# Scores of a decayed attention from unsplit fp32 operands in every tile

## The chip, the cores and the metric

One Trainium2 chip, one core. The time is device microseconds of one execution; the figure compared is the median of several runs.

## What is computed

The reference has three parts, one after the other:

```python
for t in range(S):                       # attention, state [B, H, D, D]
    cur = np.einsum('bhd,bhe->bhde', u[None] * kt, vt)
    y[:, :, t] = np.einsum('bhd,bhde->bhe', rt, state + cur)
    state = wt[:, :, :, None] * state + np.einsum('bhd,bhe->bhde', kt, vt)
x = y.reshape(B * S, H * D)
h = x @ w_in; solu = h * softmax(h); x = layer_norm(solu) * g_ln @ w_out
out = (sigmoid(x @ w_gate) * (x @ w_val)) @ w_out2
```

There are 4 batches, 8 heads of 48, 768 positions; the first MLP is 384 to 1024 to 384, the second 384 to 1536 to 384. All is fp32.

## The kernel before

**Tiles.** Attention runs in chunks of 128 positions. A tile is one chunk of one batch, 24 tiles in all, four batches to a chunk. Eight heads lie as four pairs: the first head of a pair in partitions 0 to 47, the second in 64 to 111. For a tile, DVE scans the decays twice (lines 739 and 746); POOL multiplies k by the one product (line 462) and r by the other (line 464), in place in rk_sb. TensorE then makes the scores of k against r (`scores`, line 913), DVE masks them (line 724), and TensorE adds state and masked scores into y (lines 966 and 971). POOL makes the part of the own position apart (lines 471, 475 and 444).

**The first MLP runs behind it.** In step n TensorE works on scores and y of tile n, h of tile n - 1 (`w_in_product`), the transposes of the normalised rows of tile n - 2 (`transpose_ln_first` and `_second`, line 875), and blocks of the product with w_mid for two tiles at once: one block in even steps, ahead of h, and two in odd steps, after the state's update (line 980). ACT makes Exp and Square (lines 583 and 596), DVE the maximum, solu and normalise (lines 762, 780 and 697), POOL the power for rstd (line 492).

**The order is written by hand** for each engine as a `step`, called for 4 tiles, a loop of 4 turns of 4 tiles, and 4 tiles. Engines meet by semaphores alone, so an instruction that waits holds up all that follows it on its engine. The order that matters here: ACT in an even step copies an MLP block, then the parts of r and k for tile n + 1, then lnt_hi (line 518), Exp, lnt_hi again, x_hi (line 537), the mean, Square and var_eps (line 599). In an odd step the parts come after the second lnt_hi. The transposes go through one PSUM bank: first half, copy by ACT (lnt_hi), subtraction by DVE (lnt_lo, line 671), then the second half.

**Three passes.** A product of two fp32 matrices is made from a high part (fp32r, a cast) and a low part (what the cast left out) of each: high x high, high x low, low x high (`three_pass`, lines 867 to 870). The scores of tiles 4 to 23 are made so: ACT casts k and r (lines 528 and 531), POOL subtracts (lines 431 and 436), and r lies in a block form with zeros, 2 x 128 columns to a pair, so that one product of 112 rows gives both heads, 12 products a tile. In tiles 0 to 3 the operands are unsplit fp32: one product of 48 rows for each head (line 928), eight a tile, each of them two instructions in the trace. The two heads of a pair lie in different rows of the array and write different PSUM banks. In tiles 21 and 23 the first pair's scores stand ahead of the transposes of x (line 996), the other pairs' behind them (`scores_done_before`).

After the attention the second MLP runs alone, in 6 groups of 512 tokens; the change does not touch it.

Of the kernel before, what the change touches and what calls it, by code (L numbers as in the profile page):

```python
# [25 lines left out]
def attention_and_mlps(nc, rkw, vrk, u, w_in, w_mid, g_ln, w_gate_val, w_out, out):  # L26
    fp32 = mybir.dt.float32
# [65 lines left out]
                blocks.append((j, i, o % 2, c * KD + o // 2, c * 2 + q))  # L93
        return blocks

    def scores_split(n):

        return not isinstance(n, int) or B <= n < TILES

    def state_starts(n):  # L100

        return isinstance(n, int) and n < B
# [6 lines left out]
    with ctx:  # L109
# [32 lines left out]
        q_ready = sem("q_ready")  # L142
        kr_ready = sem("kr_ready")
        k_ready = sem("k_ready")
        r_zeroed = sem("r_zeroed")
        k_hi_ready = sem("k_hi_ready")
        r_hi_ready = sem("r_hi_ready")
        k_lo_ready = sem("k_lo_ready")
        kr_lo_ready = sem("kr_lo_ready")
        r_ready_first = sem("r_ready_first")  # L150
        rk_ready = sem("rk_ready")
        urk_ready = sem("urk_ready")
# [52 lines left out]


        with ExitStack() as ph:
            with ExitStack() as over:
                stage = tensor(over, "stage", [P, KF2 * DM])
            r_hi = tensor(ph, "r_hi", [P, PAIRS, 2, C], fp32r)  # L210
            r_lo = tensor(ph, "r_lo", [P, PAIRS, 2, C], fp32r)
            k_hi = tensor(ph, "k_hi", [P, PAIRS, C], fp32r)
            k_lo = tensor(ph, "k_lo", [P, PAIRS, C], fp32r)
            tensor(ph, "stage_rest", [P, KF2 * DM - 6 * PAIRS * C])
            w_in_hi = tensor(ph, "w_in_hi", [P, KD, FF1], fp32r)
            w_in_lo = tensor(ph, "w_in_lo", [P, KD, FF1], fp32r)
            rk_sb = tensor(ph, "rk_sb", [P, 2, 2, PAIRS, C])
# [192 lines left out]
        def _(pool):  # L410
# [14 lines left out]
                                        gv_hi[:, bass.ds(m, 1), :].bitcast(fp32),  # L425
                                        ALU.subtract).then_inc(gv_split, 1)

            def kr_lo_parts(m, p):
                r, k = (rk_sb[:, p, i, :, :] for i in range(2))
                at_least(pool, k_hi_ready, m - B + 1)  # L430
                nc.gpsimd.tensor_tensor(k_lo[0:ROWS, :, :], k[0:ROWS, :, :], k_hi[0:ROWS, :, :].bitcast(fp32),
                                        ALU.subtract).then_inc(k_lo_ready, 1)
                at_least(pool, r_hi_ready, m - B + 1)
                at_least(pool, k_lo_ready, m - B + 1)
                for h in range(2):
                    last = nc.gpsimd.tensor_tensor(rows(r_lo, h)[:, :, h, :], rows(r, h),
                                                   rows(r_hi, h)[:, :, h, :].bitcast(fp32), ALU.subtract)
                last.then_inc(kr_lo_ready, 1)
                at_least(pool, kr_lo_ready, m - B + 1)

            def make_bonus(m, p):
                at_least(pool, factors_ready, m)
                at_least(pool, xt_done, m - 1)
# [5 lines left out]
            def step(m, b, c):  # L449
                p = b % 2  # L450
                if live(m, 1) and not (isinstance(m, int) and m == TILES):
                    make_bonus(m, p)
                if live(m, 0):
                    at_least(pool, rk_loaded[p], loads_of(b, m, 32))
                    at_least(pool, g_ready, m + 1)
                    if isinstance(m, int) and m < 2:
                        pool.wait_ge(gap_filled[p], 16)
                    r, k = (rk_sb[0:ROWS, p, i, :, :] for i in range(2))
                    if isinstance(m, int) and m == 0:
                        nc.gpsimd.tensor_tensor(k, k, g_sb[0:ROWS, :, 1:C + 1], ALU.mult).then_inc(kr_ready, 1)  # L460
                    else:
                        nc.gpsimd.tensor_tensor(k, k, g_sb[0:ROWS, :, 1:C + 1], ALU.mult).then_inc(k_ready, 1)
                        at_least(pool, q_ready, m + 1)
                        nc.gpsimd.tensor_tensor(r, r, wq_sb[0:ROWS, p, :, 0:C], ALU.mult).then_inc(kr_ready, 1)
                    if isinstance(m, int) and m == 1:
                        split_gv(0)
                    if scores_split(m) and b % 2 == 1:
                        kr_lo_parts(m, p)
                    at_least(pool, vrk_loaded[p], loads_of(b, m, 16))
                    rn, kn = (vrk_sb[:, p, i, :] for i in (1, 2))  # L470
                    nc.gpsimd.tensor_tensor(rn, rn, kn, ALU.mult).then_inc(rk_ready, 1)
                    if isinstance(m, int) and m == 0:
                        pool.wait_ge(u_loaded, 16)
                    at_least(pool, rk_ready, m + 1)
                    nc.gpsimd.tensor_tensor(rn, rn, u_sb[:, :], ALU.mult).then_inc(urk_ready, 1)
                    if isinstance(m, int) and m == 1:
                        pool.wait_ge(w_in_lo_made, KD)
                        nc.gpsimd.memset(r_hi[:, :, :, :].bitcast(fp32), 0.0).then_inc(r_zeroed, 1)
                        nc.gpsimd.memset(r_lo[:, :, :, :].bitcast(fp32), 0.0).then_inc(r_zeroed, 1)
                    if scores_split(m) and b % 2 == 0:  # L480
                        kr_lo_parts(m, p)
                    if isinstance(m, int) and 1 <= m < 3:
                        split_gv(m)
                if isinstance(m, int) and m == 3:
                    for k in range(KF1 // 2):
                        pool.wait_ge(w_mid_hi_made[0], k + 1)
                        pool.wait_ge(w_mid_scaled, k + 1)
                        nc.gpsimd.tensor_tensor(w_mid_lo[:, k, :], w_mid_raw(k), w_mid_hi[:, k, :].bitcast(fp32),
                                                ALU.subtract).then_inc(w_mid_lo_made[0], 1)
                if live(m, 2):  # L490
                    at_least(pool, var_ready, m - 1)
                    nc.gpsimd.tensor_tensor(rstd[:, :], var_eps[:, :], minus_half[:, :],
                                            ALU.pow).then_inc(rstd_ready, 1)
                if live(m, 0) and not (isinstance(m, int) and m < 3):
                    split_gv(m)
# [11 lines left out]
        def _(act):  # L507
# [6 lines left out]
            def lnt_hi_part(n, b, c, q):  # L514
                at_least(act, lnt_done, 2 * n - 3 + q)
                if q == 0 and b % 2 == 0:
                    at_least(act, mlp1_done, c * (2 * KD) + KD * ((b - 2) // 2))
                nc.scalar.copy(lnt_hi[:, q * (KF1 // 2):(q + 1) * (KF1 // 2), b % 2, :],
                               lnt_ps[:, :].rearrange("p (k t) -> p k t", t=P)).then_inc(lnt_hi_ready, 1)

            def kr_hi_parts(m, p):
                r, k = (rk_sb[:, p, i, :, :] for i in range(2))
                if isinstance(m, int) and m == B:
                    act.wait_ge(r_zeroed, 2)
                    act.wait_ge(w_mid_lo_made[0], KF1 // 2)
                at_least(act, k_ready, m)
                at_least(act, scores_done, m)
                nc.scalar.copy(k_hi[0:ROWS, :, :], k[0:ROWS, :, :]).then_inc(k_hi_ready, 1)
                at_least(act, kr_ready, m + 1)
                for h in range(2):  # L530
                    last = nc.scalar.copy(rows(r_hi, h)[:, :, h, :], rows(r, h))
                last.then_inc(r_hi_ready, 1)

            def x_hi_part(n):
                at_least(act, xt_done, n + 1)
# [17 lines left out]
            def step(n, b, c):  # L553
# [16 lines left out]
                blocks = mlp1_blocks(b, c)  # L570
                if b % 2 == 0:
                    keep_mlp1(blocks)
                    if not isinstance(n, int) or scores_split(n + 1):
                        kr_hi_parts(n + 1, 1)
                if live(n, 2):
                    lnt_hi_part(n, b, c, 0)
                if live(n, 1):
# [6 lines left out]
                                         accum_out=exp_sum[:, :]).then_inc(exp_done, 1)  # L584
                if live(n, 2):
                    lnt_hi_part(n, b, c, 1)
                if b % 2 == 1 and (not isinstance(n, int) or scores_split(n + 1)):
                    kr_hi_parts(n + 1, 0)
                x_hi_first = b % 2 == 0 or isinstance(n, int) and n == 1
                if live(n, 0) and x_hi_first:  # L590
                    x_hi_part(n)
# [265 lines left out]
        def _(pe):  # L857
# [54 lines left out]

            def scores(n, b, a0, a1):
                r, k = (rk_sb[:, b % 2, i, :, :] for i in range(2))
                if scores_split(n):
                    at_least(pe, kr_lo_ready, n - B + 1)
                else:
                    pe.wait_ge(kr_ready, n + 1)
                if isinstance(n, int) and n == 0:
                    pe.wait_ge(r_ready_first, 1)  # L920
                at_least(pe, scores_kept, n)
                for a in range(a0, a1):
                    if scores_split(n):
                        c0 = a % 2 * 2 * C
                        last = three_pass(scores_ps[a // 2][:, c0:c0 + 2 * C], k_hi[0:ROWS, a, :], k_lo[0:ROWS, a, :],
                                          r_hi[0:ROWS, a, :, :], r_lo[0:ROWS, a, :, :], True, True)
                    for h in range(0 if scores_split(n) else 2):
                        last = nc.tensor.matmul(scores_ps[h][:, a * C:(a + 1) * C], rows(k, h)[:, a, :],
                                                rows(r, h)[:, a, :], start=True, stop=True)
                if a1 == PAIRS:  # L930
# [5 lines left out]
            def step(n, b, c):  # L936
# [22 lines left out]
                if live(n, 0):  # L959
# [4 lines left out]
                    for a in range(PAIRS):  # L964
# [2 lines left out]
                                             state[0:ROWS, b, a, :], start=True, stop=False, skip_group_check=True)  # L967
                        for h in range(2):
                            c0 = (2 * a + h) * D
                            bank, s0 = (a // 2, (a % 2 * 2 + h) * C) if scores_split(n) else (h, a * C)  # L970
                            last = nc.tensor.matmul(y_ps[:, c0:c0 + D], scores_sb[:, bank, s0:s0 + C],
                                                    v_p[:, c0:c0 + D], start=state_starts(n),
                                                    stop=state_starts(n) or h == 1, skip_group_check=True)
                    last.then_inc(y_done, 1)
# [153 lines left out]
```

## Time and profile before

| | |
|---|---|
| median of 3 runs | 889.86 us (889.63 to 891.77) |
| span of the profiled execution | 891.3 us |
| PE busy | 846.1 us (95%) |
| DVE busy | 436.3 us (49%) |
| ACT busy | 282.5 us (32%) |
| POOL busy | 272.3 us (31%) |
| mean granted TensorE clock | 0.964 |

The profiled execution is one execution; its span is from the first to the last instruction. The split tiles lie between about 63 and 410 us. Idle time of an engine counts only where the engine that sets the end waits for it.

### The profile page before, as it was taken

The page shows a single profiled execution, that of the slowest core. Times are in us where ns is not written, and L with a number is a line of the kernel's source. Part 1 is how long each engine was busy: PE and PEld are TensorE (multiplying, and loading weights), DVE is VectorE, ACT ScalarE, POOL GpSimd, SP SyncE. Part 2 cuts the span into 40 slices and gives each one's busy share as a digit, 9 for nine tenths or more (in the row PEclk, how much of TensorE's full clock was granted, in tenths as well). Part 3 has the DMA queues.
Part 4 walks back from the last instruction along what each step waited for, and adds up shares of the span by engine and source line. Part 5 has one row for each costly group of instructions (what it writes and reads, how often), then busy time and mean ns, then how long its engine had stood idle before and what let it go on. Part 6 is the DMA issues. An engine that isn't in the chain of part 4 may idle for free.

```text
span 891.3 us, 13025 instructions
## 1 busy us (share of the span) xinstructions
PE 846.1 (95%) x4886; PEld 762.9 (86%) x4886; DVE 436.3 (49%) x775; ACT 282.5 (32%) x525; POOL 272.3 (31%) x267
## 2 busy tenths in 40 slices
PE   6879889999898998998999999999999999999998
PEld 6769879888798898888898888888888888888887
DVE  7985785776867858775413222222222322222122
ACT  2444334433443344334413222122222212212122
POOL 3776666755766657563200000000000000000000
PEclk9789999898999989999999999999999999999999
DMA  8423242242322422421311000110100100001001
GB/s 262 142 63 90 76 120 79 68 122 60 95 84 74 124 79 68 137 81 42 118 54 36 1 35 1 36 36 1 36 0 35 35 0 35 0 0 36 1 1 36
DMA packets 34290, 53.49 MB, mean 60 GB/s; under 512 B 3504, under 2 KB 26160, under 8 KB 34256
## 3 DMA queue, kind: packets, MB, share of 16 engines
q1 hardware_dynamic: 34256, 53.04, 20.1%
q8 instruction: 22, 0.36, 0.2%
q14 instruction: 12, 0.10, 0.0%
HBM read 43.59 MB, written 9.44 MB: 59 GB/s over the span
## 4 chain that ended last, share of the span: by engine, by line
PE 68%; DVE 14%; issue 6%; POOL 4%; DMA 3%; ACT 3%; SPq 2%; DVEq 0%; ACTq 0%; POOLq 0%
PE out_ps L870 6%; PE out_ps L868 6%; PE gate_ps L869 6%; PE gate_ps L870 6%; PE out_ps L869 6%; PE gate_ps L868 6%; PE val_ps L868 6%; PE val_ps L870 6%; PE val_ps L869 5%; DVE g_sb L739 3%; DVE wq_sb L746 3%; PE mlp_ps L868 2%; PE mlp_ps L869 2%; PE mlp_ps L870 2%; DMA wq_sb<-in_rkw 2%
## 5 line engine op out<-in xcount | busy, mean ns | idle before, releaser
L825 DVE TENSOR_TENSOR prod<-gate,val_ps 128x512 f32<-128x512 f32 x71 | 48.8, 688 | 256.5 <-ACT gate L624 256.5
L624 ACT ACTIVATE gate<-gate_ps 128x512 f32<-128x512 f32 x71 | 42.6, 600 | 275.9 <-PE val_ps L870 275.9
L870 PE MATMUL out_ps<-wo_hi,prod_lo 128*128 128x384 f32 x288 | 97.1, 337 | 0.0
L868 PE MATMUL out_ps<-wo_hi,prod_hi 128*128 128x384 f32 x288 | 97.0, 337 | 0.0
L869 PE MATMUL out_ps<-wo_lo,prod_hi 128*128 128x384 f32 x288 | 96.7, 336 | 0.0
L870 PE MATMUL gate_ps<-y_hi,gv_lo 128*128 128x512 f32 (+1 forms) x219 | 86.0, 393 | 0.0
L869 PE MATMUL gate_ps<-y_lo,gv_hi 128*128 128x512 f32 (+1 forms) x219 | 85.8, 392 | 0.0
L868 PE MATMUL val_ps<-y_hi,gv_hi 128*128 128x512 f32 (+1 forms) x219 | 84.7, 387 | 0.0
L868 PE MATMUL gate_ps<-y_hi,gv_hi 128*128 128x512 f32 (+1 forms) x219 | 84.7, 387 | 0.0
L870 PE MATMUL val_ps<-y_hi,gv_lo 128*128 128x512 f32 (+1 forms) x219 | 84.6, 386 | 0.0
L869 PE MATMUL val_ps<-y_lo,gv_hi 128*128 128x512 f32 (+1 forms) x219 | 84.6, 386 | 0.0
L829 DVE TENSOR_TENSOR prod_lo<-prod,prod_hi 128x512 fp32r<-128x512 f32 x71 | 49.2, 692 | 68.4 <-ACT prod_hi L635 68.3
L868 PE MATMUL h_ps<-w_in_hi,x_hi 128*128 128x512 f32 x144 | 59.0, 409 | 5.7 <-ACT h_ps L596 4.9
L868 PE MATMUL mlp_ps<-lnt_hi,w_mid_hi 128*128 128x256 f32 x192 | 62.4, 325 | 0.0
L869 PE MATMUL mlp_ps<-lnt_lo,w_mid_hi 128*128 128x256 f32 x192 | 59.6, 310 | 0.0
L870 PE MATMUL mlp_ps<-lnt_hi,w_mid_lo 128*128 128x256 f32 x192 | 59.3, 309 | 0.0
L635 ACT CAST prod_hi<-prod 128x512 fp32r<-128x512 f32 x71 | 44.3, 625 | 47.2 <-DVE prod L825 44.9
L746 DVE TENSOR_TENSOR_SCAN wq_sb<-wq_sb,ones 112x127 f32<-112x127 f32 x96 | 58.3, 667 | 0.9
L869 PE MATMUL h_ps<-w_in_lo,x_hi 128*128 128x512 f32 x144 | 57.4, 399 | 0.0
L870 PE MATMUL h_ps<-w_in_hi,x_lo 128*128 128x512 f32 x144 | 57.4, 399 | 0.0
L875 PE MATMUL lnt_ps<-ident,work 128*128 128x128 f32 x192 | 33.2, 300 | 24.8 <-DVE lnt_lo L671 23.7
L868 PEld LDWEIGHTS out_ps<-wo_hi,prod_hi 128*128 128x128 f32 x288 | 54.1, 188 | 2.7
(119 smaller groups left out, 1913.5 us busy)
## 6 DMA issues: line engine op xcount, KB each, us to landing
vrk_sb<-in_vrk SPq DMA_DIRECT2D x24, 576.0 KB, 5.3
rk_sb<-in_rkw SPq DMA_DIRECT2D x48, 192.0 KB, 3.4
wq_sb<-in_rkw SPq DMA_DIRECT2D x48, 96.0 KB, 2.3
gv_raw<-in_w_gate_val SPq DMA_DIRECT2D x24, 192.0 KB, 2.8
y_scratch<-yt_sb SPq DMA_DIRECT2D x36, 128.0 KB, 1.7
y_raw<-y_scratch SPq DMA_DIRECT2D x6, 768.0 KB, 4.3
out<-out_sb SPq DMA_DIRECT2D x5, 768.0 KB, 3.6
wo_raw<-in_w_out SPq DMA_DIRECT2D x1, 2304.0 KB, 8.7
```

The source lines that it names most:

```text
L624: nc.scalar.activation(gate[:, i, :], gate_ps[i][:, :], ACT.Sigmoid).then_inc(gate_ready, 1)
L635: nc.scalar.copy(prod_hi[i][:, :], prod[:, i, :]).then_inc(prod_hi_ready, 1)
L739: last = nc.vector.tensor_tensor_scan(g_sb[0:ROWS, a, C - 1::-1], wq[:, a, C:0:-1], one.to_broadcast([ROWS, C]), 1.0, ALU.mult, ALU.mult)
L746: last = nc.vector.tensor_tensor_scan(wq[:, a, 1:C], wq[:, a, 1:C], one.to_broadcast([ROWS, C - 1]), wq[:, a, 0:1], ALU.mult, ALU.mult)
L825: nc.vector.tensor_tensor(prod[:, i, :], gate[:, i, :], val_ps[i][:, :], ALU.mult).then_inc(prod_ready, 1)
L829: nc.vector.tensor_tensor(prod_lo[i][:, :], prod[:, i, :], prod_hi[i][:, :].bitcast(fp32), ALU.subtract).then_inc(prod_lo_ready, 1)
L868: nc.tensor.matmul(out_ap, hi, w_hi, start=first, stop=False)
L869: nc.tensor.matmul(out_ap, hi, w_lo, start=False, stop=False)
L870: return nc.tensor.matmul(out_ap, lo, w_hi, start=False, stop=last)
L875: last = nc.tensor.transpose(lnt_ps[:, j * P:(j + 1) * P], solus[b % 2][:, k * P:(k + 1) * P], ident[:, :])
```

## The change

The scores of all 24 tiles are made as those of tiles 0 to 3. The casts of k and r on ACT, the subtractions on POOL, their four tensors with two clearings, and five semaphores are gone; scores wait for POOL's product (kr_ready) in every tile. In the masked product for y the scores are read bank by head in all tiles. The staging tensor, whose place the four tensors took over after the load of the weights, keeps its place. In step 1 POOL's split of the gate weights follows the bonus products directly.

```diff
             def step(m, b, c):
...
-                    if scores_split(m) and b % 2 == 1:
-                        kr_lo_parts(m, p)
                     at_least(pool, vrk_loaded[p], loads_of(b, m, 16))
...
                     if isinstance(m, int) and m == 1:
-                        pool.wait_ge(w_in_lo_made, KD)
-                        nc.gpsimd.memset(r_hi[:, :, :, :].bitcast(fp32), 0.0).then_inc(r_zeroed, 1)
-                        nc.gpsimd.memset(r_lo[:, :, :, :].bitcast(fp32), 0.0).then_inc(r_zeroed, 1)
-                    if scores_split(m) and b % 2 == 0:
-                        kr_lo_parts(m, p)
-                    if isinstance(m, int) and 1 <= m < 3:
+                        split_gv(m)
+                    if isinstance(m, int) and m == 2:
                         split_gv(m)
...
-            def kr_hi_parts(m, p):
-                r, k = (rk_sb[:, p, i, :, :] for i in range(2))
...
                 if b % 2 == 0:
                     keep_mlp1(blocks)
-                    if not isinstance(n, int) or scores_split(n + 1):
-                        kr_hi_parts(n + 1, 1)
...
-                if b % 2 == 1 and (not isinstance(n, int) or scores_split(n + 1)):
-                    kr_hi_parts(n + 1, 0)
...
             def scores(n, b, a0, a1):
                 r, k = (rk_sb[:, b % 2, i, :, :] for i in range(2))
-                if scores_split(n):
-                    at_least(pe, kr_lo_ready, n - B + 1)
-                else:
-                    pe.wait_ge(kr_ready, n + 1)
+                at_least(pe, kr_ready, n + 1)
...
                 for a in range(a0, a1):
-                    if scores_split(n):
-                        c0 = a % 2 * 2 * C
-                        last = three_pass(scores_ps[a // 2][:, c0:c0 + 2 * C], k_hi[0:ROWS, a, :], k_lo[0:ROWS, a, :],
-                                          r_hi[0:ROWS, a, :, :], r_lo[0:ROWS, a, :, :], True, True)
-                    for h in range(0 if scores_split(n) else 2):
+                    for h in range(2):
                         last = nc.tensor.matmul(scores_ps[h][:, a * C:(a + 1) * C], rows(k, h)[:, a, :],
                                                 rows(r, h)[:, a, :], start=True, stop=True)
...
-                            bank, s0 = (a // 2, (a % 2 * 2 + h) * C) if scores_split(n) else (h, a * C)
-                            last = nc.tensor.matmul(y_ps[:, c0:c0 + D], scores_sb[:, bank, s0:s0 + C],
+                            last = nc.tensor.matmul(y_ps[:, c0:c0 + D], scores_sb[:, h, a * C:(a + 1) * C],
```

## Rows read from the trace of the kernel before

**Rows 1.** Two stretches: length, busy PE, PEld, DVE, ACT, POOL; clock, DMA.

```profile
0.00:410.00 410.00, 368.00 (x2486) 339.58 (x2487) 304.08 (x579) 163.88 (x323) 266.45 (x263) 0.92 0.35 100
410.00:891.30 481.30, 478.08 (x2401) 423.32 (x2399) 132.21 (x197) 118.63 (x202) 5.81 (x5) 1.00 0.08 26
```

**Rows 2.** Waits of the whole span: us in total, times, longest.

```profile
PEld lnt_ps L875 <- DVE lnt_lo L671: 26.1, 20, 3.1
...
ACT r_hi L531 <- POOL rk_sb L464: 11.0, 10, 1.7
```

**Rows 3.** Timeline, 111 to 119.2 us, an even tile: start, length, instruction, idle before.

```profile
113.64 2.56 DVE L746 TENSOR_TENSOR_SCAN wq_sb<-wq_sb,ones 112x127 f32<-112x127 f32 x4
114.36 1.19 POOL L462 TENSOR_TENSOR rk_sb<-rk_sb,g_sb 112x512 f32<-112x512 f32 x1 [4.92 <-DMA rk_sb<-in_rkw]
115.58 0.62 ACT L528 CAST k_hi<-rk_sb 112x512 fp32r<-112x512 f32 x1 [2.47 <-POOL rk_sb L462]
...
116.75 0.60 PE L875 MATMUL lnt_ps<-ident,work 128*128 128x128 f32 x4
...
116.94 1.23 DVE L762 TENSOR_REDUCE neg_max<-h_ps 128x1 f32<-128x1024 f32 x1 [0.75 <-PE h_ps L870]
...
117.49 1.25 ACT L531 CAST r_hi<-rk_sb 48x512 fp32r<-48x512 f32 x2 [1.29 <-POOL rk_sb L464]
...
118.77 0.59 ACT L518 CAST lnt_hi<-lnt_ps 128x512 fp32r<-128x512 f32 x1
```

**Rows 4.** Timeline, 119 to 125.5 us, the same tile's end.

```profile
119.38 1.12 ACT L583 ACTIVATE work<-h_ps,neg_max 128x1024 f32<-128x1024 f32 x1
...
119.39 0.57 PE L971 MATMUL y_ps<-vrk_sb,scores_sb 128*128 128x48 f32 x4
...
120.13 0.66 PE L875 MATMUL lnt_ps<-ident,work 128*128 128x128 f32 x4 [0.17 <-DVE lnt_lo L671]
...
120.89 0.56 DVE L679 TENSOR_TENSOR y_sb<-y_ps,y_sb 128x384 f32<-128x384 f32 x1
...
121.50 0.55 PE L996 MATMUL y_ps<-ident,y_sb 128*128 128x128 f32 x3
...
122.08 0.48 ACT L537 CAST x_hi<-y_ps 128x384 fp32r<-128x384 f32 x1 [0.67 <-PE y_ps L996]
...
123.32 0.60 PE L948 MATMUL kt_ps<-ident,rk_sb 112*128 112x112 f32 x4
...
124.19 0.20 ACT L599 ACTIVATE var_eps<-sq_sum 128x1 f32<-128x1 f32 x1
...
124.30 0.47 PE L868 MATMUL h_ps<-w_in_hi,x_hi 128*128 128x512 f32 x1 [0.38 <-ACT h_ps L596]
...
124.47 0.86 POOL L492 TENSOR_TENSOR rstd<-var_eps,minus_half 128x1 f32<-128x1 f32 x1 [0.86 <-ACT var_eps L599]
...
125.36 0.97 DVE L697 TENSOR_SCALAR work<-work,neg_mean,rstd 128x1024 f32<-128x1024 f32 x1
```

**Rows 5.** The stretch from y's last product to the second transposes, odd tile.

```profile
131.79:133.64 1.85, 0.00 (x1) 0.00 (x1) 1.80 (x3) 0.54 (x1) 1.69 (x2) 1.00 0.00 0
```

**Rows 6.** PE's timeline, 50.5 to 52.3 us: tile 3, unsplit scores.

```profile
50.58 0.49 PE L996 MATMUL y_ps<-ident,y_sb 128*128 128x128 f32 x3
51.00 1.16 PE L928 MATMUL scores_ps<-rk_sb 48*128 48x128 f32 x16
52.26 0.32 PE L948 MATMUL kt_ps<-ident,rk_sb 112*128 112x112 f32 x1
```

**Rows 7.** POOL's timeline, 197 to 198.5 us.

```profile
197.41 0.55 POOL L492 TENSOR_TENSOR rstd<-var_eps,minus_half 128x1 f32<-128x1 f32 x1 [1.96 <-ACT var_eps L599]
```

**Rows 8.** From y's end to normalise, ten even tiles: the longest, and the sum.

```profile
191.31:197.99 6.68, 5.94 (x34) 5.65 (x35) 5.41 (x12) 4.19 (x9) 4.51 (x6) 0.74 0.26 72
...
sum 57.59, PE 46.83 PEld 41.95 DVE 49.30 ACT 39.29 POOL 45.38; mean PE 4.68 PEld 4.19 DVE 4.93 ACT 3.93 POOL 4.54
```

**Rows 9.** Two neighbouring pairs of tiles, from an odd tile's second transposes on.

```profile
277.72:312.38 34.66, 32.22 (x227) 29.91 (x227) 26.04 (x50) 14.52 (x30) 23.31 (x23) 0.94 0.32 91
...
312.38:348.56 36.18, 33.48 (x227) 31.17 (x227) 25.80 (x50) 14.58 (x30) 23.16 (x23) 0.92 0.31 87
```

## What is predicted

> **What bounds the kernel now.** I read the stretches first: up to 410 us TensorE is busy 368.0 of 410 us, after it 478.1 of 481.3 [rows 1]. The second stretch has no scores and nothing to give, so the whole answer lies in the 42 us of gaps in the first, and in TensorE's own work there. The waits come next: PE's largest is for DVE's lnt_lo, and behind that DVE stands ACT, which itself waits for POOL before it casts r [rows 2]. A loop turn has two even and two odd tiles; I read one pair, 98.93 to 133.64 us, as a type.
>
> **The even tile.** DVE's scans of q end at 116.20 (113.64 + 2.56), POOL's r product follows, and ACT, in program order, casts k (115.58), waits, casts r in 1.25 us (117.49), and only then copies lnt_hi (118.77) [rows 3]. That copy wants only the transposes that PE had done at 117.35 (116.75 + 0.60) [rows 3]. So lnt_lo and the Exp (119.38) come about 1.5 us late; PE's second transposes sit until 120.13, and DVE's y_sb addition starts at 120.89 though y's last product ended at 119.96 (119.39 + 0.57) [rows 4]. From there one chain runs without a pause: y_sb, solu, the state, x_lo, lnt_lo, factors, and normalise at 125.36 [rows 4].
>
> **The odd tile.** Behind normalise DVE does mask, scans, maximum and lnt_lo on end, while PE, through with y, waits 1.85 us for that lnt_lo [rows 5]. The time of a pair is therefore set by the DVE chain from y_sb(even) to lnt_lo(odd), then by PE from there back to y(even). What starts normalise earlier by x starts the next pair earlier by x.
>
> **What goes.** ACT loses the two kinds of cast, 0.62 + 1.25 us a tile [rows 3]; POOL loses three subtractions a tile, and its two products for the bonus, which stood behind them in odd tiles, move forward. No DMA is moved; on SP the load of the next gate weights waits for POOL's split, which comes no later.
> In the even tile the copy then follows its transposes at about 117.4, and lnt_lo follows the maximum, which ends at 118.17 [rows 3]: ready near 118.9, while PE is in y until 119.96. PE's wait of 0.17 us goes, and with it the 0.16 us by which the next product normally overlaps the reported end (three transposes take 0.49 us [rows 6], so they start 0.11 apart at 0.27 each). The Exp follows the maximum too, ends near 119.5, and y_sb can start as y ends.
> What is late next: after y's end (call it 0) the second transposes start at -0.16. x_hi starts 1.95 us after them (122.08 - 120.13), as PE's order is kept. From x_hi's start to the end of var_eps is 2.31 us (124.39 - 122.08, ACT in order: x_hi, mean, Square, var_eps). POOL's rstd starts 0.08 later and takes 0.55 us where it meets nothing on DVE [rows 7]; normalise follows 0.03 later. Sum: -0.16 + 1.95 + 2.31 + 0.08 + 0.55 + 0.03 = **4.76 us**. DVE's own route is shorter: 4.47 (125.36 - 120.89) and the few hundredths by which y_sb follows y. If rstd meets DVE as at 124.47, where it took 0.86, it is 5.07.
> In the ten pairs with split scores the distance from y's end to normalise is 57.59 us in all, from about 5.4 up to 6.68 [rows 8]. With 4.76 each, 57.6 - 47.6 = **10.0 us** go; with 5.07, 6.9. The tiles 21 and 23, whose first scores stand ahead of the transposes of x, also lose a wait for POOL; it lies inside these distances.
>
> **TensorE's own part.** From the transposes of x to those of k a split tile takes 1.82 us (121.50 to 123.32) [rows 4], tile 3 with unsplit scores 1.68 (50.58 to 52.26), where the end is a wait for DVE's state [rows 6]. So 0.14 us less, at full clock; more if the state is early. For the scores of odd tiles PE then waits for Square anyway (0.38 us of it shows before 124.30 in the chain of h [rows 4]), so it gains nothing; in even ones nothing waits between lnt_lo and y, and it counts: 10 x 0.15 = **1.5 us**. Bounds: 0 if the entry from a 256-column product costs more than the one after a transpose, 2.5 if leaving is cheaper than tile 3 shows.
> Sixteen records take 1.16 us there [rows 6] although each fp32 product is two of them. The Trainium skill (FP8 and Floating Point Precision, TensorE Precision Notes) counts four passes for true fp32; twelve fp32r products become, column by column, a third more work by that. Taken alone it would make the ten even tiles some 0.5 us longer each, an estimate, and the whole gain 5 us instead of 11.5. The trace of tile 3 does not agree for two row tiles. The skill's page TensorEngine Tiling (Key Properties) says that a change of tiling mode drains the engine; tile 3's stretch holds such an entry and perhaps all of the exit.
>
> The two clearings of r_hi and r_lo on POOL in tile 1 go as well. Behind them POOL's split and DVE's scans got in each other's way; they will do so somewhat earlier instead. I take 0; one such product of POOL, 1.2 us long [rows 3], bounds it either way.
>
> **The clock.** Each long wait of the odd tile is followed by a stretch at 1.2 GHz. Most pairs have a mean clock near 0.95, four have 0.92 or less; a neighbouring two differ by 36.18 - 34.66 = 1.5 us [rows 9]. The one at 191.31 fell in an even tile (clock 0.74 over 6.68 us [rows 8]), after a wait that goes. If the four long stretches become short ones, 6 us more go; if four short ones become long, 6 come back. As an even wait that fed one goes and the odd wait gets no longer, I take 2.5 us.
>
> **Sum.** 10.0 + 1.5 + 2.5 = 14 us. The profiled execution has a span of 891.3 us; the median of the three runs is 889.86, 1.4 lower than that span, and I take the difference from the median: **876 us**.
>
> **Rivals.**
> A, the forecast, 870 to 881 us: 0.72.
> B, half of it: the maximum is not free to go at 116.9 but is held by the scans, because the load of the decays comes late. lnt_lo then stays late in even tiles and only part of the 10 us is had. For: the scans end only 0.74 us before the maximum starts [rows 3]. Against: the slack up to y's end is about as much again. 3 to 7 us gained, some 885 us: 0.15.
> C, the fp32 products do not run two at a time in the loop: sixteen in a row at 0.11 us, as the transposes of tile 3 follow each other [rows 6], are 1.76 us and an entry, some 0.5 us a tile more than now, 5 us over even tiles; the ACT part stays. About 884 us: 0.03.
> D, the change does not do what it says for the end: normalise or the odd lnt_lo is held by something that I take as covered (POOL's gate split, the load of q). Within 0.3% (2.7 us, about what a measurement of this kernel can tell from no change), 889 us: 0.06.
> E, slower: the scores now end sooner and use fewer rows of the array, the gap before h in the even tile's wake grows from 0.4 to about 0.7 us, and the clock falls there as it did at 191.31. By that row a fall costs 6.68 - 5.4 = 1.3 us on the way to normalise, and where it goes on into the odd wait's own low stretch up to 1.5 more, as between the two pairs of [rows 9]: 1.3 to 2.8 us a pair, 13 to 28 in ten, against the 11.5 gained. At 2.3 a pair it is 901 us. It decides from about 1.2 us a pair on, so it must happen in nearly all of them. Against: tile 3 had the same order at full speed, sixteen records in 1.16 us [rows 6]. 0.04.
>
> **How the numbers follow.** The likeliest is A, 876. The range takes A with its bounds (6.9 + 0 up to 10 + 2.5 + 6) and B's better half: 870 to 884; left out are B's rest, D and E, and a little of A's far end. Faster by over 0.3%: A, B and C, 0.90; within: 0.06; slower: 0.04.
>
> **What would show it.** Right: ACT's copy of lnt_hi in even tiles ends before the maximum does; PE's waits for lnt_lo are ten, not twenty; y_sb starts within 0.1 us of y's end; normalise 4.7 to 5.1 us after it; PE still waits some 1.6 us in odd tiles; the stretch from transposes of x to those of k is about 1.7 us; after the first stage nothing differs. Wrong: the maximum starts on the scans; k's transposes come later than now; the granted clock falls at h of odd tiles; normalise waits for anything but rstd.

## The result, and the profile after

The changed kernel takes 868.9 us (median of 4 runs, 867.3 to 871.96), beside 890.4 for the kernel before on the same chip (4 runs, 889.63 to 891.77): the ratio is 0.977 [0.974, 0.980], a gain of 21.5 us where 14 were forecast. The value lies 1.1 us below the low end of the range.

The profiled execution took 867.3 us, its span is 865.6. First the page of the kernel after, busy time by engine:

```profile
PE 825.0 (95%) x4966; PEld 738.7 (85%) x4966; DVE 431.5 (50%) x775; ACT 246.2 (28%) x465; POOL 194.2 (22%) x205
```

Then two stretches of it, cut where the attention and the first MLP end (length, busy PE, PEld, DVE, ACT, POOL; clock, DMA):

```profile
0.00:384.30 384.30, 346.84 (x2566) 315.41 (x2567) 299.16 (x579) 127.93 (x263) 188.26 (x201) 0.96 0.37 107
384.30:865.60 481.30, 478.15 (x2402) 423.34 (x2400) 132.34 (x197) 118.30 (x202) 5.90 (x5) 1.00 0.08 25
```

Against [rows 1] the second stretch is the same 481.3 us. All 25.7 us between the two profiled executions (891.3 - 865.6) lie in the first. Its gaps on PE fell from 42.0 us (410 - 368.0) to 37.5 (384.3 - 346.8) only; PE's own busy time there fell by 21 us, and the granted clock rose from 0.92 to 0.96. A reader who looks at the gaps alone finds less than a fifth of the gain.

The waits of the kernel after, total, times, longest:

```profile
PEld lnt_ps L824 <- DVE lnt_lo L620: 19.7, 10, 3.2
```

Twenty such waits in [rows 2] have become ten: those of the odd tiles. The even tile that answers to [rows 3, 4] shows why. This is the timeline of the kernel after, 112 to 121 us:

```profile
112.65 0.60 PE L824 MATMUL lnt_ps<-ident,work 128*128 128x128 f32 x4
112.85 1.23 DVE L711 TENSOR_REDUCE neg_max<-h_ps 128x1 f32<-128x1024 f32 x1 [0.51 <-PE h_ps L819]
113.29 0.59 ACT L484 CAST lnt_hi<-lnt_ps 128x512 fp32r<-128x512 f32 x1 [4.27 <-PE lnt_ps L824]
114.19 1.12 ACT L534 ACTIVATE work<-h_ps,neg_max 128x1024 f32<-128x1024 f32 x1 [0.32 <-DVE neg_max L711]
115.29 0.57 PE L912 MATMUL y_ps<-vrk_sb,scores_sb 128*128 128x48 f32 x4
115.70 0.62 PE L824 MATMUL lnt_ps<-ident,work 128*128 128x128 f32 x4
115.90 0.56 DVE L628 TENSOR_TENSOR y_sb<-y_ps,y_sb 128x384 f32<-128x384 f32 x1
116.93 0.49 PE L937 MATMUL y_ps<-ident,y_sb 128*128 128x128 f32 x3
117.35 1.16 PE L870 MATMUL scores_ps<-rk_sb 48*128 48x128 f32 x16
117.46 0.48 ACT L490 CAST x_hi<-y_ps 128x384 fp32r<-128x384 f32 x1 [0.51 <-PE y_ps L937]
117.83 0.21 ACT L543 ACTIVATE neg_mean<-solu_sum 128x1 f32<-128x1 f32 x1
118.44 0.60 PE L890 MATMUL kt_ps<-ident,rk_sb 112*128 112x112 f32 x4
119.34 0.20 ACT L548 ACTIVATE var_eps<-sq_sum 128x1 f32<-128x1 f32 x1
119.45 0.47 PE L817 MATMUL h_ps<-w_in_hi,x_hi 128*128 128x512 f32 x1 [0.41 <-ACT h_ps L545]
119.62 0.72 POOL L458 TENSOR_TENSOR rstd<-var_eps,minus_half 128x1 f32<-128x1 f32 x1 [3.98 <-ACT var_eps L548]
119.86 0.55 DVE L641 TENSOR_REDUCE factors<-vrk_sb 128x8 f32<-128x384 f32 x1
120.38 0.97 DVE L646 TENSOR_SCALAR work<-work,neg_mean,rstd 128x1024 f32<-128x1024 f32 x1
```

ACT copies lnt_hi at 113.29, 0.04 after its transposes; the copy ends at 113.88, before the maximum does (114.08). The second transposes start 0.16 before y's reported end (115.86), y_sb 0.04 after it, normalise 4.52 after it. DVE goes from factors to normalise without idle time; rstd is ready a little earlier, at 120.34. From the transposes of x to those of k it is 1.51 us (116.93 to 118.44), where [rows 4] has 1.82.

The same distance from y's end to normalise in all ten pairs of the kernel after, as [rows 8] had it: one of the first eight, tile 21's pair, and the sum.

```profile
115.86:120.38 4.52, 4.11 (x40) 3.50 (x39) 4.43 (x9) 3.08 (x7) 0.76 (x2) 1.00 0.36 101
...
347.83:352.03 4.20, 2.98 (x27) 2.25 (x25) 3.84 (x8) 2.66 (x6) 0.59 (x2) 1.00 0.70 166
...
sum 44.56, PE 38.82 PEld 32.49 DVE 43.21 ACT 29.98 POOL 8.35; mean PE 3.88 PEld 3.25 DVE 4.32 ACT 3.00 POOL 0.83
```

That is 57.59 - 44.56 = 13.0 us. The other half of a pair, from the odd tile's second transposes to the end of y in the next even tile, has no gap on PE at all. First the kernel before, two of ten pairs and the sum; then the kernel after:

```profile
62.86:85.20 22.34, 22.34 (x149) 21.36 (x149) 11.71 (x25) 9.57 (x20) 13.35 (x13) 0.86 0.29 81
98.93:119.96 21.03, 21.02 (x149) 20.04 (x149) 13.48 (x25) 9.69 (x20) 13.39 (x13) 0.92 0.29 85
...
sum 213.46, PE 213.44 PEld 203.59 DVE 125.61 ACT 92.50 POOL 131.98; mean PE 21.34 PEld 20.36 DVE 12.56 ACT 9.25 POOL 13.20
```

```profile
128.67:149.44 20.77, 20.77 (x155) 19.65 (x156) 12.90 (x27) 6.72 (x15) 9.16 (x10) 0.92 0.29 85
162.26:181.53 19.27, 19.27 (x155) 18.15 (x156) 13.12 (x27) 6.66 (x15) 9.20 (x10) 1.00 0.30 92
...
sum 202.25, PE 202.23 PEld 190.88 DVE 127.06 ACT 66.03 POOL 92.06; mean PE 20.22 PEld 19.09 DVE 12.71 ACT 6.60 POOL 9.21
```

Another 11.2 us (213.46 - 202.25). The kernel before has none of these stretches at full clock: its clocks are 0.86, 0.87, or 0.91 to 0.93. After, three have 1.00, and such a one is 1.5 us shorter than its neighbours at 0.92. The rest of a pair, from normalise to the odd tile's transposes, is 81.3 us in all in both kernels. So the ten pairs, 352.3 us before (62.86 to 415.19) and 328.1 after (61.43 to 389.57), gave 24.2 us (13.0 + 11.2); the last 1.4 lie ahead of them, in the first four tiles. The profiled execution of the kernel after is the fastest of its four, with the highest mean clock (0.982; the others 0.973 to 0.978), which is one reason why these 25.7 us are more than the 21.5 of the medians.

### The profile page after: what moved, and what is told of

It reads as the page before. It is cut to its first block, busy times and chain, and to the rows that moved or that the text cites. A ratio compares the mean times of both kernels' runs of the same rounds, so it can differ in the third digit from the quotient of the medians.

```text
span 865.6 us, 12982 instructions
## 1 busy us (share of the span) xinstructions
PE 825.0 (95%) x4966; PEld 738.7 (85%) x4966; DVE 431.5 (50%) x775; ACT 246.2 (28%) x465; POOL 194.2 (22%) x205
## 4 chain that ended last, share of the span: by engine, by line
PE 79%; DVE 13%; issue 4%; POOL 2%; ACT 0%; DMA 0%; DVEq 0%; SPq 0%; POOLq 0%
PE out_ps L819 6%; PE out_ps L817 6%; PE gate_ps L818 6%; PE gate_ps L819 6%; PE out_ps L818 6%; PE gate_ps L817 6%; PE val_ps L819 6%; PE val_ps L817 6%; PE val_ps L818 6%; PE mlp_ps L817 3%; PE mlp_ps L818 3%; PE mlp_ps L819 3%; DVE g_sb L688 3%; DVE wq_sb L695 2%; PE y_ps L912 2%
## 5 line engine op out<-in xcount | busy, mean ns | idle before, releaser
L817 PE MATMUL mlp_ps<-lnt_hi,w_mid_hi 128*128 128x256 f32 x192 | 60.4, 315 | 0.0
L484 ACT CAST lnt_hi<-lnt_ps 128x512 fp32r<-128x512 f32 x48 | 28.1, 586 | 111.2 <-PE lnt_ps L824 110.6
L818 PE MATMUL mlp_ps<-lnt_lo,w_mid_hi 128*128 128x256 f32 x192 | 57.8, 301 | 0.0
```

Source lines behind the costliest of these rows:

```text
L817: nc.tensor.matmul(out_ap, hi, w_hi, start=first, stop=False)
L818: nc.tensor.matmul(out_ap, hi, w_lo, start=False, stop=False)
```

## Experiments

The theory was that ACT's casts, by their place in front of lnt_hi, held the even tile, and that the rest came from shorter scores and from the clock. The rivals were: POOL's subtractions, ACT's busy time as such, and the order alone without the new scores. Ratios are against the kernel before on the same chip; in the groups of runs its median was 887.6 to 890.8 us, and medians of different groups compare no more closely than that. No kernel here leaves out work of the reference; several add work that nobody reads.

**1. The casts put back, unread** (`spare_casts`). The kernel after, with ACT's casts of k and r at their old place and with their old waits; the scores don't read them.

```diff
+            def spare_casts(m, p):
...
+                nc.scalar.copy(k_hi[0:ROWS, :, :], k[0:ROWS, :, :])
+                at_least(act, kr_ready, m + 1)
+                for h in range(2):
+                    last = nc.scalar.copy(rows(r_hi, h)[:, :, h, :], rows(r, h))
...
                     keep_mlp1(blocks)
+                    if split_then:
+                        spare_casts(n + 1, 1)
```

> The changed kernel, with ACT's casts of k and r put back at their old places and with their old waits, into tensors that nothing reads; the scores stay unsplit. Theory 'order' (the casts stood ahead of lnt_hi and Exp in even tiles and held DVE's chain): normalise is back at about 5.4 us or more after the end of y, PE waits for lnt_lo in even tiles again, and 13 us of work come back, more with the clock: 882 to 889 us. Theory 'products' (TensorE's shorter scores made the gain): within 2 us of the changed kernel, 869.

Measured: 891.12 us, ratio 1.001 [0.998, 1.004]. The whole gain is gone. Waits, and the sum from y's end to normalise:

```profile
PEld lnt_ps L850 <- DVE lnt_lo L646: 27.2, 20, 3.1
```

```profile
sum 60.03, PE 46.73 PEld 38.60 DVE 51.22 ACT 42.17 POOL 9.37; mean PE 4.67 PEld 3.86 DVE 5.12 ACT 4.22 POOL 0.94
```

All twenty waits are back, and the distances are 2.4 us longer in all than before the change. A shorter PE and a relieved POOL together are worth nothing while the casts stand there.

**2. The same casts, placed behind** (`spare_behind`): in even tiles after lnt_hi and Exp.

```diff
                                          accum_out=exp_sum[:, :]).then_inc(exp_done, 1)
+                if b % 2 == 0 and split_then:
+                    spare_casts(n + 1, 1)
                 if live(n, 2):
                     lnt_hi_part(n, b, c, 1)
```

> The changed kernel with unread casts of k and r on ACT, as many as in the kernel before, but in even tiles behind lnt_hi and Exp; scores unsplit, so nobody waits for the casts. If their place did the harm, normalise comes 4.5 to 5 us after the end of y and the time is 868 to 873 us. If ACT's busy time did it, 880 to 890, as with the casts in their old place (891).

Measured: 872.34 us, ratio 0.980 [0.977, 0.984]. PE's waits for lnt_lo are ten again (16.7 us), and in the tile that was read normalise comes 4.58 us after y's end (116.98 to 121.56). The same instructions cost some 22 us in one place and some 3 in the other. ACT's busy time was not the matter, but what stood behind the casts.

**3. POOL's subtractions put back, unread** (`spare_pool`), at their old places.

```diff
+                nc.gpsimd.tensor_tensor(k_lo[0:ROWS, :, :], k[0:ROWS, :, :], k[0:ROWS, :, :],
+                                        ALU.subtract).then_inc(spare_k_done, 1)
...
+                for h in range(2):
+                    last = nc.gpsimd.tensor_tensor(rows(r_lo, h)[:, :, h, :], rows(r, h), rows(r, h), ALU.subtract)
```

> The changed kernel, with POOL's three subtractions a tile put back at their old places, into tensors that nothing reads; ACT has no casts. Theory 'order': POOL's time is free, normalise stays at 4.5 us after the end of y, and the time within 2 us of 869. Rival 'POOL' (the subtractions, or the bonus products behind them, were what held the chain): 878 to 885 us.

Measured: 870.7 us, ratio 0.978 [0.975, 0.981]. POOL's part is free within what can be told.

**4. The order alone** (`split_behind`): the kernel before, split scores kept, with the casts of even tiles behind lnt_hi and Exp, and POOL's subtractions behind the bonus products.

```diff
                     keep_mlp1(blocks)
-                    if not isinstance(n, int) or scores_split(n + 1):
-                        kr_hi_parts(n + 1, 1)
...
                                          accum_out=exp_sum[:, :]).then_inc(exp_done, 1)
+                if b % 2 == 0 and (not isinstance(n, int) or scores_split(n + 1)):
+                    kr_hi_parts(n + 1, 1)
+                    r_hi_parts(n + 1, 1)
```

> The kernel before, with split scores, but in even tiles ACT casts k and r behind lnt_hi and Exp, and POOL subtracts behind the bonus products. All of the computation is kept. Theory 'order': normalise comes 4.6 to 5 us after the end of y in place of 5.4 to 6.7, PE's even waits for lnt_lo go, 9 to 12 us are gained without any change of the scores, and some more by the clock: 866 to 880 us. The scores of odd tiles come some 2 us later, which the odd wait takes up. Theory 'products': no gain, 888 to 891 us.

Measured: 889.7 us, ratio 0.999 [0.997, 1.001]: a miss. The even tile did what was expected (y_sb 0.04 and normalise 5.0 us after y's end), and nothing was gained. The timeline, 120 to 127 us, shows where it went:

```profile
121.47 0.49 PE L999 MATMUL y_ps<-ident,y_sb 128*128 128x128 f32 x3
...
121.97 2.58 POOL L436 TENSOR_TENSOR r_lo<-rk_sb,r_hi 48x512 fp32r<-48x512 f32 x2
...
124.61 0.39 PE L871 MATMUL scores_ps<-r_hi,k_hi 112*128 112x256 f32 x1 [2.64 <-POOL r_lo L436]
...
126.84 0.77 PE L871 MATMUL h_ps<-w_in_hi,x_hi 128*128 128x512 f32 x1
```

With the casts late, r_lo is late, and the scores of the odd tile wait 2.64 us for it. All ten do (28.6 us of PE's waits). The odd tile's own wait for lnt_lo is gone in exchange, and a pair still takes 34.4 us. The wait has moved from the transposes to the scores. So the gain needs both: ACT's place freed and scores that wait neither for the casts nor for r_lo. Of the versions run, only those with unsplit scores have both; no other order of the split scores was tried. The wait also brings the low clock: from 126.84 to 130.00 the granted clock is 0.59, and the first h product shows 0.77 us, where it is 0.47 in the kernel after. That was the mechanism of rival E, in another place.

**5. The scores head by head** (`by_head`): the kernel after with four products of the first heads, then four of the second.

```diff
-                for a in range(a0, a1):
-                    for h in range(2):
+                for h in range(2):
+                    for a in range(a0, a1):
```

> The changed kernel with the scores in another order: four products of the first heads, then four of the second, so that neighbours use the same rows of the array. If the two row tiles run beside each other only in alternation, sixteen records take 1.7 us in place of 0.9, of which the ten even tiles feel all and the odd ones little: 875 to 880 us. If the order does not matter (the products are cheap by themselves), 869 as the changed kernel.

Measured: 879.0 us, ratio 0.988 [0.985, 0.991]. The timeline, 120 to 123 us:

```profile
120.26 0.49 PE L937 MATMUL y_ps<-ident,y_sb 128*128 128x128 f32 x3
120.68 1.71 PE L870 MATMUL scores_ps<-rk_sb 48*128 48x128 f32 x16
122.32 0.60 PE L890 MATMUL kt_ps<-ident,rk_sb 112*128 112x112 f32 x4
```

The sixteen records take 1.71 us instead of 1.16, and the stretch to the transposes of k is 2.06 us instead of 1.51. That is rival C's sixteen in a row, for which it reckoned 1.76 us. From transposes to transposes the split takes 1.82 us [rows 4], the unsplit scores 0.24 more head by head and 0.31 less in alternation, so against the kernel before C's price is 0.24 us a tile and not 0.5. The expectation's 0.9 us for the alternation is 1.16 in [rows 6] too. Alternating products change both the rows of the array and the PSUM bank; which of the two makes the difference is not shown.
The Trainium skill counts four passes for true fp32 (FP8 and Floating Point Precision, TensorE Precision Notes), from which the prediction's estimate was 0.5 us more a tile. The trace bears out the sign for one tile at a time, at half the size. The Trainium skill also says that different tiles can load and multiply in parallel (TensorEngine Tiling (Array Packing), Key Properties); 1.16 against 1.71 us agrees with it, for products that alternate.

**6. The odd wait filled, after** (`fill_after`): the kernel after, with seven products into a bank that is overwritten later, between y and the second transposes of odd tiles, where PE waits 1.7 us anyway.

```diff
                     last.then_inc(y_done, 1)
+                if b % 2 == 1 and blocks and not (isinstance(n, int) and n == TILES - 1):
+                    at_least(pe, yt_kept, blocks[0][1])
+                    for _ in range(7):
+                        nc.tensor.matmul(mlp1_ps[:, 0:HALF], w_in_hi[:, 0, 0:P], w_in_hi[:, 0, 0:HALF],
+                                         start=True, stop=True)
```

> The changed kernel with seven products of 512 columns (1.6 us at full clock) on TensorE into a bank that is free, in the wait of each odd tile between y and the second transposes; nothing reads them. Theory 'order' counts 13 us of the gain as work, 2.3 as shorter scores and about 9 as fewer stretches at 1.2 GHz. If these stretches come from the odd waits, they go: each of the seven left costs 1.5 us, so 857 to 860 us, with pairs of 32.1 us throughout. If the clock falls for another cause, or the fillers hold the transposes up, 869 or more.

Measured: 856.85 us, ratio 0.965 [0.960, 0.969], mean clock 0.993. The fillers, and then the ten pairs in one stretch and two neighbouring pairs:

```profile
123.34 1.86 PE L919 MATMUL mlp_ps<-w_in_hi 128*128 128x512 f32 x7
125.22 0.66 PE L824 MATMUL lnt_ps<-ident,work 128*128 128x128 f32 x4
```

```profile
61.04:378.41 317.37, 311.43 (x2363) 280.52 (x2364) 249.26 (x487) 107.32 (x228) 152.53 (x158) 1.00 0.34 98
93.14:125.22 32.08, 31.65 (x241) 28.54 (x242) 24.83 (x50) 10.86 (x24) 15.57 (x17) 1.00 0.35 99
125.22:157.29 32.07, 31.65 (x242) 28.53 (x242) 24.82 (x50) 10.90 (x24) 15.69 (x17) 1.00 0.35 99
```

The second transposes still come 1.7 us after y, since lnt_lo sets them, so the fillers cost nothing. But the clock stays at 2.4 GHz through all ten pairs, and each of the first eight is as short as the shortest of these in the kernel after (32.07). This version beats both kernels, the one after by 12 us in the medians (ratio 0.965 against 0.977).

**7. The odd wait filled, before** (`fill_before`): the same lines in the kernel before.

> The kernel before with the same seven products in the odd waits. If the stretches at 1.2 GHz come from the waits: four long ones at about 3 us and six short ones at 1.5 go, up to 20 us: 870 to 875 us, and the distance to the changed kernel with fillers is then the work alone, about 15 us. If stretches stay because of the even waits, 875 to 885. If the clock was no part of it, 890.

Measured: 872.29 us, ratio 0.982 [0.978, 0.986], clock 0.990. The ten pairs in one stretch, the sum from y's end to normalise, and that from the odd tile's transposes to the end of y:

```profile
61.10:393.20 332.10, 320.66 (x2283) 292.42 (x2284) 245.04 (x487) 142.80 (x288) 229.35 (x218) 0.99 0.33 93
```

```profile
sum 56.70, PE 46.66 PEld 41.47 DVE 49.07 ACT 39.13 POOL 45.72; mean PE 4.67 PEld 4.15 DVE 4.91 ACT 3.91 POOL 4.57
```

```profile
sum 193.50, PE 193.48 PEld 183.42 DVE 118.06 ACT 91.66 POOL 132.99; mean PE 19.35 PEld 18.34 DVE 11.81 ACT 9.17 POOL 13.30
```

With the odd waits filled in both kernels, the change is worth 872.29 - 856.85 = 15.4 us: its gain without nearly all of the clock's part. In `fill_after` the same two sums are:

```profile
sum 44.52, PE 38.78 PEld 32.44 DVE 43.15 ACT 29.97 POOL 8.36; mean PE 3.88 PEld 3.24 DVE 4.32 ACT 3.00 POOL 0.84
```

```profile
sum 191.52, PE 191.49 PEld 180.12 DVE 128.20 ACT 65.33 POOL 93.54; mean PE 19.15 PEld 18.01 DVE 12.82 ACT 6.53 POOL 9.35
```

So the chain of the even tile is worth 12.2 us (56.70 - 44.52) and the scores 2.0 (193.50 - 191.52). Up to 0.7 of the 12.2 is still clock: in the last pair of number 7 the granted clock is 0.75 over the 6.00 us from y's end to normalise (380.05 to 386.05), where the pair before it takes 5.27.

**8. Casts and fillers together** (`fill_casts`): number 1 with the lines of number 6.

> The changed kernel with the fillers in the odd waits and with unread casts in their old place. With the clock held, its distance to the changed kernel with fillers (856.85) is the work that the casts' place costs, 13 us by the profile, and its distance to the kernel before with fillers (872.29) is what shorter scores give, 2.3 us: 870 us. If the scores were worth more than that, 865 or less; if nothing, 872.

Measured: 876.09 us, ratio 0.985 [0.982, 0.987]: a miss, slower than number 7, which has the longer scores. In the waits, first number 7, then this one:

```profile
DVE g_sb L739 <- DMA wq_sb<-in_rkw: 16.2, 11, 2.0
```

```profile
DVE g_sb L714 <- DMA wq_sb<-in_rkw: 20.7, 11, 2.5
```

TensorE is again 2.0 us shorter up to y (191.53 against 193.50), but the distance to normalise is 2.8 longer (59.48 against 56.70). With the casts in place the even tile hangs on the load of the decays, the scans, POOL's product and the casts. That load is issued behind the state's update of the odd tile, and comes no earlier when the scores are short; DVE only waits 4.5 us more for it. This is read from the two traces; no run tried it alone. So the 2.0 us for the scores hold only with the chain freed, as in number 1. The 2.8 hold one even tile of 6.99 us at a granted clock of 0.76. The rest of the 4.4 us between the two profiled executions is a start 1.7 us later in the first tiles and 1.9 us behind the last normalise; for these no cause was found.

**9. Head by head, filled** (`fill_by_head`): number 5 with the lines of number 6.

> The changed kernel with the fillers, and the scores head by head. The score stretch is 0.55 us longer in ten even tiles, so 862 to 863 us with the clock held; the rest of the 10 us that this order cost without fillers was then the clock. If it is 866 or more, the order costs more than its own length.

Measured: 863.59 us, ratio 0.969 [0.966, 0.973]. A pair takes 32.64 us, 0.56 more than the 32.08 of number 6, which is the longer scores of the even tile. Against number 6 the order costs 6.7 us, and 10.1 without fillers; the difference is clock again.

## Why the prediction was wrong

**The bound and the mechanism** were right in the main. The copy of lnt_hi ends before the maximum; PE's waits for lnt_lo are ten; y_sb starts 0.04 us after y's end; PE still waits 1.71 us in odd tiles (1.6 foreseen); after the first stage nothing differs. Numbers 1 and 2 show that the place of ACT's casts was the cause. Number 3 shows that POOL's part was rightly taken as nothing.

**The step that failed first is the clock, "I take 2.5 us".** With the odd waits filled, 15.4 us of the 21.5 are left, so by the medians the clock gave 6.1, uncertain by some 3 us since the medians belong to different groups of runs; by the two profiled executions it is 24.2 in the ten pairs against 332.10 - 317.37 = 14.7 with fillers (numbers 7 and 6), so 9.5. The low stretches fall differently in each execution, and the profiled one of the kernel after has the highest clock of its four; between 6 and 9.5, roughly, is what can be said. The prediction reckoned only with the four long low stretches becoming short, and held even that to less than half. In the profiled execution they did become short; besides, three of the ten odd waits were followed by none. The 1.4 us ahead of the ten pairs are not put down to the change: the first pair starts between 61.04 and 63.06 us in the traces of all versions, and 0.06 apart in numbers 6 and 7.

**The chain of the even tile, "4.76 us", measured 4.52** in eight pairs and 4.20 in two, and gave 13.0 us instead of 10.0 (12.2 with the odd waits filled). The step that failed is the choice of the route. The prediction added up the route over rstd and called DVE's own, 4.47 and a few hundredths, the shorter one. In the eight pairs DVE's own ends last: y_sb starts 0.04 after y's end, normalise 4.48 after y_sb and straight behind factors. Only in the pairs of tiles 21 and 23 does DVE wait for rstd, 0.21 us each. That normalise waits for anything but rstd was one of the prediction's signs of being wrong. The route over rstd came out shorter than its sum, since three terms were off:
- "x_hi starts 1.95 us after them": it is 1.76 (115.70 to 117.46). In [rows 4] the transposes of x at 121.50 had waited for the late y_sb (120.89 + 0.56).
- "From x_hi's start to the end of var_eps is 2.31 us, ACT in order": it is 2.08 (117.46 to 119.54). In the kernel before, the mean had waited for the sum of solu, late by the same late y_sb; now it starts 0.37 after x_hi.
- "POOL's rstd 0.55": it is 0.72.

With these, 4.76 - 0.19 - 0.23 + 0.17 is 4.51, so that the two routes now end within a few hundredths of each other. Two of the terms had been read from the disturbed tile, and carried the stall that the sum meant to remove. The tiles 21 and 23 were not worked out apart; their 0.3 us each is 0.6 of the 3.

**TensorE's own part, 1.5 us, measured 2.0** (193.50 - 191.52). The prediction took it from the scores of an odd tile and of tile 3, which stand behind the transposes of x. There the stretch fell by 0.31 us (1.82 to 1.51), with the entry as in tile 3 (116.93 to 117.35 after, 50.58 to 51.00 in [rows 6]) and a quicker exit, since tile 3's had ended on a wait for DVE's state, which the prediction had named as a reason for more. But the scores that count are those of even tiles, and they stand behind products of 256 columns. From the first of them to the transposes of k, first number 7, then number 6:

```profile
101.72 0.28 PE L868 MATMUL scores_ps<-r_hi,k_hi 112*128 112x256 f32 x1
...
103.16 0.55 PE L948 MATMUL kt_ps<-ident,rk_sb 112*128 112x112 f32 x4
```

```profile
100.59 1.16 PE L870 MATMUL scores_ps<-rk_sb 48*128 48x128 f32 x16
101.68 0.60 PE L890 MATMUL kt_ps<-ident,rk_sb 112*128 112x112 f32 x4
```

That is 1.44 and 1.09 us. The last product of 256 columns starts 0.11 us ahead of the scores in number 7 and 0.21 in number 6, and a few hundredths more are lost around them, so 0.20 us a tile is left.

**The rivals.** B, the maximum held by the scans, did not come: it starts 0.51 us after DVE is free, on PE's h (112.85). But the load of the decays that B feared does set the tile as soon as the casts are back (number 8). C's sixteen in a row come with the other order of the same products, at half its price (number 5). D is excluded by the result. E, a gap before h that lets the clock fall, did not come: the gap grew to 0.41 us only, where 0.7 was feared, and the granted clock is 1.00 in all ten stretches from y's end to normalise. With a wait of 2.64 us ahead of the scores the clock does fall at h (number 4).

**The range** reached down to 870 by 10 + 2.5 + 6, which is 871.4 from the median. It bounded the scores and the clock on the good side, but gave the chain only a bad side (5.07), as if 4.76 could not be less, though DVE's own route of 4.51 stood beside it.

## What to carry to other kernels

When a stall is taken out, read the durations of what follows it from a tile that does not have the stall, or take off each part that waited for the same late work, and then ask again which of two near routes ends last. Look for an instruction that waits with ready work behind it on its engine: the cost is in its place, not in its busy time, and moving it pays only if those who need its result don't wait instead. And price what TensorE's clock does after each remaining wait as a term of its own; idle time that cannot be removed may be filled with products nobody reads.

## What was not expected of the hardware

- Sixteen records of unsplit fp32 products, 48 rows each, take 1.16 us when the two row tiles (and with them the PSUM banks) alternate and 1.71 one after the other.
- Odd waits of the same length had different sequels in the kernel after. Before both stretches TensorE had been idle for 1.7 us at a granted clock of 1.00; behind the one, part of the time was granted at 1.2 GHz, behind the other none. What decides it stays open. The waits, and the 2.93 us behind each:

```profile
126.96:128.67 1.71, 0.00 (x0) 0.00 (x0) 1.66 (x2) 0.54 (x1) 1.69 (x2) 1.00 0.00 0
128.67:131.60 2.93, 2.93 (x21) 2.93 (x22) 2.20 (x5) 1.25 (x3) 1.46 (x2) 0.76 0.00 0
...
160.53:162.26 1.73, 0.00 (x2) 0.00 (x1) 1.67 (x2) 0.54 (x1) 1.69 (x2) 1.00 0.00 0
162.26:165.20 2.94, 2.94 (x26) 2.94 (x27) 2.21 (x5) 1.25 (x3) 1.45 (x2) 1.00 0.00 0
```

- Seven unread products, 1.86 us in all, in each of those waits kept the clock at 2.4 GHz and gave 12 us in the kernel after.
- POOL's power for one column took 0.55, 0.72 or 0.86 us beside different work of DVE [rows 4, 7]; what makes the difference was not tried.
